# Attention: row sums of the probabilities as a 65th column of the value product

**Profiler page.** How to read it: one execution, slowest core, us unless ns; L and a number is a source line. 1 busy time by engine, 2 the same in 40 slices (tenths; PEclk the granted TensorE clock), 3 DMA queues, 4 the chain that set the end, 5 groups by cost and what they waited for, 6 DMA issues and landing times.

```text
span 1083.3 us, 21629 instructions
## 1 busy us (share of the span) xinstructions
PE 981.5 (91%) x6814; PEld 845.9 (78%) x6815; DVE 477.8 (44%) x1511; ACT 440.0 (41%) x985; POOL 492.8 (45%) x454
## 2 busy tenths in 40 slices
PE   5999999999579999999999999337999999999997
PEld 5898898898468888887888887226787887888996
DVE  3767767767631111113111113486555465545110
ACT  4776776776242222234222225012333433434431
POOL 8454454453052222225222225134866967758671
PEclk9999999999679999999999999556999999999999
DMA  6555555552361111114111110043334323343420
GB/s 142 148 145 144 146 146 143 147 145 79 108 228 67 39 39 39 39 39 174 49 39 39 39 36 28 18 156 107 117 125 181 112 106 116 136 176 118 152 81 30
DMA packets 55698, 111.66 MB, mean 103 GB/s; under 512 B 7472, under 2 KB 23984, under 8 KB 55664
## 3 DMA queue, kind: packets, MB, share of 16 engines
q1 hardware_dynamic: 46528, 84.10, 25.7%
q0 software_dynamic: 9136, 27.12, 7.2%
HBM read 91.42 MB, written 19.78 MB: 103 GB/s over the span
## 4 chain that ended last, share of the span: by engine, by line
PE 76%; DVE 6%; issue 5%; DVEq 3%; ACT 3%; DMA 3%; POOL 3%; POOLq 1%; ACTq 0%; SPq 0%
PE ps_bank L996 5%; PE ps_bank L861 5%; PE ps_bank L1012 4%; PE ps_bank L843 4%; PE ps_bank L845 4%; PE ps_bank L844 4%; PE ps_bank L862 4%; PE ps_bank L863 4%; PE ps_bank L1014 4%; PE ps_bank L1013 4%; PE ps_bank L998 4%; PE ps_bank L997 4%; PE ps_bank L733 3%; PE ps_bank L722 3%; PE ps_bank L750 3%
## 5 line engine op out<-in xcount | busy, mean ns | idle before, releaser
L1472 DVE TENSOR_TENSOR sb_hl<-ps_bank,sb_hh 128x512 fp32r<-128x512 f32 x52 | 35.6, 685 | 227.6 <-ACT sb_hh L1125 227.6
L1055 ACT ACTIVATE sb_probs<-sb_masked,sb_neg_max 128x260 f32<-128x260 f32 (+1 forms) x192 | 94.3, 492 | 66.6 <-DVE sb_neg_max L1255 63.4
L512 POOL TENSOR_TENSOR sb_kl<-sb_k_raw,sb_kh 128x768 fp32r<-128x768 f32 x32 | 58.6, 1830 | 120.0 <-ACT sb_kh L1068 119.8
L597 POOL TENSOR_TENSOR sb_w2l<-sb_w_raw,sb_w2h 128x1024 fp32r<-128x1024 f32 x44 | 106.0, 2427 | 5.2 <-ACT sb_w2h L1111 5.1
L649 POOL TENSOR_TENSOR sb_w1l<-sb_w_raw,sb_w1h 128x1024 fp32r<-128x1024 f32 x32 | 76.5, 2413 | 43.1 <-ACT sb_w1h L1106 42.8
L996 PE MATMUL ps_bank<-sb_xh,sb_w1h 128*128 128x384 f32 x256 | 94.2, 368 | 0.5 <-DVE sb_xl L1528 0.5
L1255 DVE CUSTOM_DVE_ANT_0 sb_masked<-ps_bank,sb_mask 128x260 f32<-128x260 f32 (+1 forms) x192 | 75.7, 400 | 33.6 <-PE ps_bank L722 31.3
L861 PE MATMUL ps_bank<-sb_w2h,sb_hh 128*128 128x512 f32 x208 | 86.2, 415 | 3.7
L998 PE MATMUL ps_bank<-sb_xh,sb_w1l 128*128 128x384 f32 x256 | 86.8, 339 | 0.0
L997 PE MATMUL ps_bank<-sb_xl,sb_w1h 128*128 128x384 f32 x256 | 86.7, 339 | 0.0
L843 PE MATMUL ps_bank<-sb_w1h,sb_xh 128*128 128x512 f32 x208 | 83.2, 400 | 3.5 <-DVE sb_w1l L1461 1.8
(11 more groups left out here) (305 smaller groups left out, 2511.3 us busy)
## 6 DMA issues: line engine op xcount, KB each, us to landing
sb_w_raw<-w1b SPq DMA_DIRECT2D x8, 2048.0 KB, 8.7
sb_w_raw<-w2b SPq DMA_DIRECT2D x8, 2048.0 KB, 11.0
sb_q_raw<-qT SPq DMA_DIRECT2D x64, 192.0 KB, 3.5
sb_k_raw<-kT SPq DMA_DIRECT2D x64, 192.0 KB, 3.6
sb_v<-v_tiles SPq DMA_DIRECT2D x32, 192.0 KB
x_rows<-sb_x_pair SPq DMA_DIRECT2D x16, 384.0 KB, 3.6
sb_w_raw<-w1a SPq DMA_DIRECT2D x3, 2048.0 KB, 8.5
sb_w_raw<-w2a SPq DMA_DIRECT2D x3, 2048.0 KB, 9.9
```

**Timings so far.**

| | before |
|---|---|
| time, median of three | 1085.03 us |
| profiled execution, its own time | 1085.05 us |
| its span in the trace | 1083.3 us |
| TensorE busy | 981.5 us (91%) |
| VectorE busy | 477.8 us (44%) |
| ScalarE busy | 440.0 us (41%) |
| GpSimd busy | 492.8 us (45%) |
| 100 to 150 us (attention): TensorE / VectorE / ScalarE / GpSimd busy | 47.42 / 35.16 / 35.58 / 23.00 us |
| 40 to 250 us: ScalarE's accumulator reads (L1055) | 155 of 188 ns mean, 29.2 us |
| 40 to 250 us: VectorE's addition of 1e-9 (L1267) | 26 of 875 ns mean, 22.8 us |
| granted TensorE clock, 100 to 150 us | 1.00 |

**Task.**

```python
scores = scale * np.matmul(q, k.transpose(0, 1, 3, 2))
keep = is_sink | in_window
scores = np.where(keep, scores, -1000000000.0)
scores = scores - np.max(scores, axis=-1, keepdims=True)
a = np.exp(scores)
a = a / (np.sum(a, axis=-1, keepdims=True) + 1e-09)
return np.matmul(a, v)
...
x = _moe_ref(x=x, **moe_kwargs)
return _moe2_ref(x=x, **moe2_kwargs)
```

**Modification.** The values in SBUF get a 65th column that GpSimd sets to one before the loads; the four sink rows get it too. Each value product has 65 columns instead of 64, and its last column is the sum of the row's probabilities. ScalarE's exponential no longer accumulates and no longer waits for the normalization of the head before. The normalization waits for the value products first, adds 1e-9 to the six sum columns from PSUM into a free stretch of the same bank, takes the reciprocals from there into SBUF, and multiplies as before. The values are loaded in pieces of 64 floats, since a row in SBUF is now 65 wide.

```diff
@@ -85,7 +85,7 @@
         probs = [sb(f"probs{a}", [P, 2 * P + SINK]) for a in range(2)]
         prob_sum = [sb(f"prob_sum{a}", [P, QB]) for a in range(2)]
         probs_t = [sb(f"probs_t{a}", [P, 3 * P]) for a in range(2)]
-        v_sink = [sb(f"v_sink{a}", [P, D]) for a in range(2)]
+        v_sink = [sb(f"v_sink{a}", [P, D + 1]) for a in range(2)]
         x_pair = sb("x_pair", [P, QB, P])
         x_pair_t = sb("x_pair_t", [P, QB // 2, P])
         wg1_sb = sb("wg1", [P, DC, E])
@@ -205,7 +205,7 @@
             q_hl = [sb_early(f"q_hl{a}", [P, S], F32R) for a in range(2)]
             kh = [sb_early(f"kh{a}", [P, QB, P + SINK], F32R) for a in range(2)]
             kl = [sb_early(f"kl{a}", [P, QB, P + SINK], F32R) for a in range(2)]
-            v_sb = [sb_early(f"v{a}", [P, QB, D]) for a in range(2)]
+            v_sb = [sb_early(f"v{a}", [P, QB, D + 1]) for a in range(2)]
 
         w1h, w1l = sb("w1h", [P, DC, F], F32R), sb("w1l", [P, DC, F], F32R)
         w2h, w2l = sb("w2h", [P, FC, DM], F32R), sb("w2l", [P, FC, DM], F32R)
@@ -358,8 +358,8 @@
                     sp.dma_start(k_raw[a][ps], kT[pair * 2 + a]).then_inc(qk_loaded[a], 16)
 
             def load_v(a, pair):
-                sp.dma_start(v_sb[a][:].rearrange("p t d -> p (t d)"), v[pair * 2 + a]).then_inc(v_loaded[a], 16)
-                sp.dma_start(v_sink[a][0:SINK], v[pair * 2 + a, 0:SINK, 0:D]).then_inc(v_loaded[a], 16)
+                sp.dma_start(v_sb[a][:, :, 0:D], v[pair * 2 + a].rearrange("p (t d) -> p t d", d=D)).then_inc(v_loaded[a], 16)
+                sp.dma_start(v_sink[a][0:SINK, 0:D], v[pair * 2 + a, 0:SINK, 0:D]).then_inc(v_loaded[a], 16)
 
             for a in range(2):
                 load_qk(a, 0)
@@ -475,6 +475,9 @@
                                pattern=[[1, P]], channel_multiplier=-1)
             pool.drain()
 
+            for a in range(2):
+                pool.memset(v_sb[a][:, :, D:], 1.0)
+                pool.memset(v_sink[a][0:SINK, D:], 1.0)
             pool.memset(mask0[:, 0:SINK], 0.0)
             pool.memset(mask1[:, 0:SINK], 0.0)
 
@@ -742,7 +745,7 @@
 
                     pe.wait_ge(normed, n * 2 + a + 1)
                 pe.wait_ge(pt_copied[g % 2], n * QB + g // 2 + 2)
-                o = o_ps[a][:, i * D:(i + 1) * D]
+                o = o_ps[a][:, i * (D + 1):(i + 1) * (D + 1)]
                 if i == 0:
                     mm = pe.matmul(o, probs_t[g % 2][:, 0:P], v_sb[a][:, 0], start=True, stop=True)
                 else:
@@ -1046,15 +1049,11 @@
             act.copy(next_spare(), zero[:]).then_inc(pt_copied[0], 1)
 
             def exps(n, g):
-                a, i = g // QB % 2, g % QB
                 act.wait_ge(masked, n * G + g + 1 + SB)
 
                 act.wait_ge(pt_ready, n * G + g + 1)
-                if i == 0:
-                    act.wait_ge(normed, n * 2 + g // QB + 1)
                 act.activation(probs[g % 2][:, 0:width(g)], masked_scores[g % 2][:, 0:width(g)], ACT.Exp,
-                               bias=neg_max[g % 2][:], scale=-1.0, accum_out=prob_sum[a][:, i:i + 1]
-                               ).then_inc(exp_done, 1)
+                               bias=neg_max[g % 2][:], scale=-1.0).then_inc(exp_done, 1)
 
             def copy_probs(n, g):
                 act.wait_ge(pt_ready, n * G + g + 3)
@@ -1263,17 +1262,16 @@
 
             def normalize(n, a):
 
-                dve.wait_ge(exp_done, n * G + (a + 1) * QB + 2)
-                dve.tensor_scalar(prob_sum[a][:], prob_sum[a][:], 1e-9, None, ALU.add)
-                dve.drain()
-                dve.reciprocal(prob_sum[a][:], prob_sum[a][:])
-                dve.drain()
+                sums = o_ps[a][:, 0:QB * (D + 1)].rearrange("p (i d) -> p i d", d=D + 1)
+                share = o_ps[a][:, QB * (D + 1):QB * (D + 2)]
                 dve.wait_ge(pv_done, n * G + (a + 1) * QB + 2)
-
+                dve.tensor_scalar(share, sums[:, :, D], 1e-9, None, ALU.add)
+                dve.drain()
+                dve.reciprocal(prob_sum[a][:], share)
+                dve.drain()
                 dve.wait_ge(x_stored, n * 16 + 16)
                 dve.wait_ge(xt_ready, n * 2 + 3)
-                dve.tensor_tensor(x_pair[:, :, a * D:(a + 1) * D],
-                                  o_ps[a][:, 0:QB * D].rearrange("p (i d) -> p i d", d=D),
+                dve.tensor_tensor(x_pair[:, :, a * D:(a + 1) * D], sums[:, :, 0:D],
                                   prob_sum[a][:].unsqueeze(2).to_broadcast([P, QB, D]), ALU.mult).then_inc(normed, 1)
 
             def copy_x(n, half):
```

More of the change, by code:

```diff
@@ L1264, in normalize @@
             def normalize(n, a):
-                dve.wait_ge(exp_done, n * G + (a + 1) * QB + 2)
-                dve.tensor_scalar(prob_sum[a][:], prob_sum[a][:], 1e-9, None, ALU.add)
+                sums = o_ps[a][:, 0:QB * (D + 1)].rearrange("p (i d) -> p i d", d=D + 1)
+                share = o_ps[a][:, QB * (D + 1):QB * (D + 2)]
+                dve.wait_ge(pv_done, n * G + (a + 1) * QB + 2)
+                dve.tensor_scalar(share, sums[:, :, D], 1e-9, None, ALU.add)
                 dve.drain()
-                dve.reciprocal(prob_sum[a][:], prob_sum[a][:])
+                dve.reciprocal(prob_sum[a][:], share)
                 dve.drain()
-                dve.wait_ge(pv_done, n * G + (a + 1) * QB + 2)
                 dve.wait_ge(x_stored, n * 16 + 16)
                 dve.wait_ge(xt_ready, n * 2 + 3)
-                dve.tensor_tensor(x_pair[:, :, a * D:(a + 1) * D],
-                                  o_ps[a][:, 0:QB * D].rearrange("p (i d) -> p i d", d=D),
+                dve.tensor_tensor(x_pair[:, :, a * D:(a + 1) * D], sums[:, :, 0:D],
                                   prob_sum[a][:].unsqueeze(2).to_broadcast([P, QB, D]), ALU.mult).then_inc(normed, 1)
```

**After the run.** New time over old: 0.9879, so faster.

The changed kernel takes 1072.59 us (median of three, 1071.8 to 1073.36), against 1085.03 us: ratio 0.9879, 95% interval 0.9857 to 0.9902, 12.4 us faster. The profiled execution's span is 1071.6 us (1083.3 before).

What follows compares the result with a forecast made beforehand. TensorE, busy about 95% of attention, sets the pace. Its wait gives 6.5 to 13.5 us over 15 pairs, accumulator reads 1 to 3 us more; added columns cost at most 1.6 us, probably hidden: 1073 us, range 1066 to 1080.

Steps and rivals of the forecast that it cites:

- The hold-up: Second head's normalization: VectorE's SBUF-to-SBUF addition (1.49 us) waits for GpSimd's subtraction; about 1.25 us of it goes.
- The 0.24 us that the prediction took for the addition's own time: VectorE's addition to 128x6 sums (L1267): 0.24 us at its shortest, against 1.49 us beside GpSimd's subtraction.
- 1.25: VectorE's hold-up at the addition in each pair of heads: about 1.25 us goes with the move to PSUM.
- only its own wait: TensorE's gain per pair: 0.43 us shown, up to about 0.9 us; over 15 pairs 6.5 to 13.5 us.
- its upper bound of 0.9 us: TensorE's wait per pair, if transposes of x from 132.62 on count 0.11 us each: up to about 0.9 us.
- The accumulator reads: ScalarE, between exponential and transpose: 192 reads of 0.19 us go, shortening remaining waits, 1 to 3 us more.
- the two ranges: Gains in attention: 6.5 to 13.5 us from TensorE's wait over 15 pairs, 1 to 3 us from accumulator reads.
- What was to stay: Before the scores: the wait for GpSimd stays, 3.5 us in 13 pairs.
- The added costs: Value products: one column in 64, at most 1.6 us, probably hidden; value loads in 256-byte pieces stay off the path.
- the way to slower that the prediction named: DMA queue: small pieces make queries, keys and values 1 us late per pair; about 1092 us; slower 0.05.

**Why the prediction was right.**

**The main cause.** VectorE's addition of 1e-9 to 128x6 sums, from SBUF to SBUF, waited until a subtraction of GpSimd ended: once in each pair of heads it took about 1.5 us instead of 0.16 us. The masking of the next blocks stood behind it, and with it the exponential and TensorE's transposes. The change makes the addition in PSUM, where it is not held. With only the addition's output, and with it the reciprocal's source, put into PSUM, the kernel before took 1072.78 us (ratio 0.9882, 0.9866 to 0.9899), as fast as the whole change (1072.59 us); with the addition put back between two places of SBUF, the changed kernel took 1085.79 us (ratio 1.0003). The sums by a 65th column, in themselves, are worth nothing in either direction that the runs can tell.

**The hold-up was read from two ends that lay together.** The prediction took it from the addition ending 0.02 us after GpSimd's subtraction, and from VectorE's reads of PSUM that kept their length beside it. That step held, and further than it was read. The 0.24 us that the prediction took for the addition's own time are the end of a hold-up too: the first head's addition starts late in its subtraction and ends with it, as here in the timeline of the kernel before, 137.5 to 139.6 us:

```profile
137.76 1.82 POOL L518 TENSOR_TENSOR sb_q_hl<-sb_q_raw,sb_q_hl 64x768 fp32r<-64x768 f32 x1 [0.16 <-issue]
...
139.37 0.25 DVE L1267 TENSOR_SCALAR sb_prob_sum<-sb_prob_sum 128x6 f32<-128x6 f32 x1
```

Of this kernel's 32 additions 30 end 0.02 to 0.04 us after a subtraction, and the two after the last subtraction, at 269.20 and 273.40 us, take 0.16 us. So about 1.33 us of VectorE's time were to be had in a pair, not 1.25. With the subtraction cut into four instructions the addition ended with the first of them and was at most 0.293 us long between 40 and 250 us; that kernel took 1078.74 us, the other half of the gain going to the longer subtraction. The Trainium skill says the same of such pairs: by "SBUF — State Buffer", section "Who interferes with whom", VectorE in a 2-port mode, which a tensor_scalar can enter, contends with GpSimd for one pair of ports, and whoever comes second is blocked for the other's whole instruction. The traces agree: 1.49 us behind one long instruction, at most 0.293 us behind four short ones. The Trainium skill's page "Advanced Engine Details and Errata", section "Mode Summary", asks for source and destination in SBUF for the 2-port mode; the trace agrees, since the addition with its source in SBUF and its output in PSUM took 0.156 to 0.159 us, never more. That the ports are what holds the addition no run shows; that it waits for GpSimd's instruction they do.

**What TensorE gets back.** The prediction said that TensorE gains only its own wait, 0.43 us shown in the record and up to 0.9 us when the transposes of x before it are counted at 0.11 us each. That count gives less: three transposes from 132.62 on end at 132.95, and 0.65 us are left until 133.60, or 9.8 us over 15 pairs instead of 13.5. The measured gain is 0.88 us in a pair (16.24 to 15.36 us). It can be read between two starts, from the next head's first scores to the scores of the step after. In the kernel before:

```profile
131.56 0.32 PE L722 MATMUL ps_bank<-sb_kh,sb_q_hl 128*128 128x128 f32 x1 [0.26 <-POOL sb_q_hl L518]
...
133.90 0.37 PE L722 MATMUL ps_bank<-sb_kh,sb_q_hl 128*128 128x260 f32 x1
```

And in the kernel after, where the first of the two starts at 125.27:

```profile
126.79 0.36 PE L725 MATMUL ps_bank<-sb_kh,sb_q_hl 128*128 128x260 f32 x1
```

That is 2.34 us before and 1.52 us after, 0.82 us less. Of these 0.65 us lie between the starts of the transposes of x and of the probabilities (0.98 and 0.33 us): the wait that the prediction named, at its true length. The record shows 0.43 us of it because the ends of overlapping matmuls are modelled. Another 0.12 us lie in front of the transposes of x, which start 1.06 us after the first scores before and 0.94 us after: they waited for the late multiplication, which ended at 132.01 + 0.56 = 132.57, a wait that the prediction did not name. So its mechanism held, but its upper bound of 0.9 us did not follow from its working and was right by luck.

**The accumulator reads were sized too high.** The prediction gave them 1 to 3 us of their own, since each lay between an exponential and its transpose. With the reads put back into the changed kernel it took 1073.46 us, and the intervals of the two overlap almost wholly (0.9870 to 0.9903 against 0.9857 to 0.9902); as these are wide enough to hide a microsecond or more, the pairs decide: 15.34 us with the reads, 15.36 us without. Without the hold-up no wait of TensorE's matmuls for ScalarE is left between 40 and 250 us, with the reads or without, so 0.19 us more or less in front of them is slack. With the reads out TensorE waits 0.09 us longer for GpSimd in each pair (5.1 us in 14 waits against 3.8), so it may be that what they freed went there; that was not tried.

**Luck in the number.** The middles of the two ranges, 10 us for the hold-up and 2 us for the reads, add up to the 1073 us. The hold-up was worth all of the 12.4 us and the reads about nothing, so a size too low and one too high made up for each other.

**What was to stay, stayed.** The scores of the next head still wait for GpSimd, about 0.36 us in each pair (0.27 us before), though the trace of after names VectorE's masking as what ended that wait. In the kernel with the subtraction in four, which makes it 0.44 us longer, this wait grew by 0.44 us in each pair.

**The added costs did not show.** The value products last 275 ns with 64 columns and with 65, beside a weight load of 192 ns, and a pair takes 15.35 us with only the addition in PSUM and 15.34 us with the 65th column and the accumulators. The value loads in pieces of 256 bytes raise the packets of 40 to 250 us from 21,790 to 41,465 and the queue's share from 55.7% to 61.1%; the way to slower that the prediction named, queries, keys and values coming late by 1 us in each pair, did not occur, and no wait of TensorE for a load appears between 40 and 250 us. (Its 1092 us for that case do not come out of its terms: 1 us in each of 16 pairs on top of 1073 us is 1089.)

**What remains unshown.** In the 15 pairs, from the first head's multiplication of the first pair to that of the last, the lead of the kernel after grows from 26.40 - 25.36 = 1.04 us to 269.80 - 255.56 = 14.24 us, by 13.2 us or 0.88 us a pair. Yet attention ends only 12.5 us earlier. At the very last head 0.58 us are lost: the addition and the reciprocal, made ready earlier in the kernel before, now come behind the last value product, and TensorE stands 1.24 us there instead of 0.65 us. From the last multiplication to the last addition of logits the kernel before took 277.88 - 274.46 = 3.42 us and the one after 265.37 - 260.80 = 4.57 us, another 1.15 us: TensorE's granted clock is 0.56 and 0.50 there, and its last two groups of six small matmuls take 1.45 and 1.43 us instead of 0.83 each. Why the clock fell ahead of these matmuls in one kernel and only at their end in the other was not tried. The longer stand alone does not decide it: in the kernel with the subtraction in four TensorE stood 0.65 us, as before, and the second group took 1.41 us. Where the first 1.04 us come from was not tried either; with only the addition in PSUM they are 0.47 us.

**What to carry to other kernels.**

When a small operation of VectorE lasts many times its shortest, compare its end with the end of what GpSimd runs, and mind that the shortest may itself be the end of a wait. If the ends agree, putting the output of the operation into PSUM may be enough (a copy with its source there was not held either, 0.15 us each time), and no work needs to move to another engine. Take the worth of it from the engine that sets the pace, between two starts of its instructions on either side of the wait. A change that does several things is best asked which single line carries it: here one operand did, and the rest was neutral.

**What the runs showed of the hardware that was not expected.**

- A reciprocal of 128x6 sums from SBUF to SBUF is not held by GpSimd: in the kernel with the subtraction in four it ran at 111.87, inside the second piece (111.73 to 112.32), in 0.19 us, and all 27 between 40 and 250 us took 0.191 to 0.193 us. So not each operation of VectorE between two places of SBUF waits.
- At the end of attention, after the last dense products, the granted clock of TensorE went from 1.00 to 0.50 (of 2.4 GHz, so 1.2 GHz) ahead of the last twelve small matmuls in the kernel after, and only at their end in the kernel before. These windows (stretch, its length, then busy us and count of TensorE's matmuls and weight loads, VectorE, ScalarE and GpSimd, granted clock, DMA share and GB/s), three of the kernel after and then two of the kernel before, show it; the matmuls took 1.45 + 1.43 us instead of 2 x 0.83, about 1.2 us more:

```profile
260.00:262.00 2.00, 0.76 (x7) 0.63 (x7) 0.93 (x4) 2.00 (x3) 0.00 (x0) 1.00 0.00 0
262.00:264.00 2.00, 1.68 (x10) 1.44 (x8) 0.55 (x1) 0.72 (x2) 0.00 (x0) 0.56 0.63 197
264.00:266.00 2.00, 1.34 (x7) 1.24 (x6) 0.55 (x2) 0.00 (x0) 0.00 (x0) 0.50 0.00 0
...
276.00:278.00 2.00, 1.57 (x12) 1.48 (x12) 0.34 (x2) 0.95 (x2) 0.00 (x0) 0.93 0.65 195
278.00:280.00 2.00, 0.00 (x0) 0.00 (x0) 1.70 (x5) 0.00 (x0) 0.00 (x0) 0.50 0.00 0
```
